# The next step's third level ahead of the keys' transposes and the output, in an attention kernel fused with two mixtures

## The edit

The list of slots is built so that within a slot the next step's level stands first and the keys' transposes and the output behind it. The place of y's transposes (TRX) in their slot stays what it was, as nothing stood in that slot yet when they were put in. The order in which the attention's tasks take the three banks changes with the list.

```diff
         for j in range(STEPS_T + 1):
             level = n - 4 * j + AHEAD
-            if level == LEVELS:
-                tasks += [(TRK, j, 0), (YOUT, j, 0)]
-        for j in range(STEPS_T + 1):
-            level = n - 4 * j + AHEAD
             if 0 <= level < LEVELS:
                 tasks.append((LVL, j, level))
             if level == 0:
...
             if level == LEVELS:
-                slots[at(n) + 2].insert(0, (TRX, j, 0))
+                slots[at(n) + 2].append((TRX, j, 0))
+        for j in range(STEPS_T + 1):
+            level = n - 4 * j + AHEAD
+            if level == LEVELS:
+                tasks += [(TRK, j, 0), (YOUT, j, 0)]
         for j in range(STEPS_T):
             level = n - 4 * j + AHEAD
             if level == LEVELS:
                 tasks.append((SCALE, j, 0))
```

## What the kernel has to compute

```python
for t in range(S):                                   # attention with a decaying state, S = 768, D = 48
    state = alpha[:, :, t, :, None] * state + np.einsum('bhd,bhe->bhde', k[:, :, t], v[:, :, t])
    y[:, :, t] = np.einsum('bhd,bhde->bhe', q[:, :, t], state)
x = y.transpose(0, 2, 1, 3).reshape(3072, 384)
x = (1 / (1 + np.exp(-(x @ w_gate))) * (x @ w_val)) @ w_out            # 384 -> 1536 -> 384
for e in range(4):                                                     # 384 -> 1024 -> 384, by domain
    out += p[:, e:e + 1] * (np.maximum(x @ w1[e], 0) @ w2[e])
```

## Baseline

| What | Measured |
|---|---|
| time, median of 3 | 1361.83 us |
| the profiled execution: time, span | 1360.53 us, 1358.6 us |
| TensorE busy (matmul) | 1340.8 us, 99% of the span |
| TensorE weight loads | 1241.7 us, 91% |
| VectorE, ScalarE, GpSimd busy | 851.2, 737.7, 964.3 us |
| TensorE in the chain that ended last | 91% |
| TensorE's waits from 60 to 115 us (the first tile) | 1.3 us in 4 waits |
| TensorE's waits from 115 to 553 us (the rest of the attention) | 1.1 us in 2 waits |
| weight loads for keys' transposes (L773), 60 to 553 us | 68, four to a step |

### Profiler output for the unedited kernel

One profiled execution on the slowest core, in us unless ns is written; L12 is line 12 of the kernel. 1 busy time (PEld: TensorE's weight loads), 2 busy tenths in 40 slices (PEclk: granted clock), 3 DMA queues, 4 the chain that ended last, 5 costly groups with the idle time before them and its releaser, 6 DMA issues.

```text
span 1358.6 us, 33183 instructions
## 1 busy us (share of the span) xinstructions
PE 1340.8 (99%) x12834; PEld 1241.7 (91%) x12834; DVE 851.2 (63%) x1362; ACT 737.7 (54%) x1502; POOL 964.3 (71%) x925
## 2 busy tenths in 40 slices
PE   7999999999999999999999999999999999999999
PEld 6899999999999999998999999999989999999998
DVE  8986656465655556245666666657665656666666
ACT  6655545464555545346555555555655555555552
POOL 6775546465554557388898989887987787877772
PEclk9999999999999999999999999999999999999999
DMA  9431312222131221002111010101030101010001
GB/s 331 127 113 57 113 57 92 78 81 89 57 112 57 92 75 40 13 12 71 35 32 39 24 46 23 47 23 46 24 116 24 47 24 47 23 37 32 23 12 70
DMA packets 42424, 83.72 MB, mean 62 GB/s; under 512 B 5824, under 2 KB 31168, under 8 KB 42304
## 3 DMA queue, kind: packets, MB, share of 16 engines
q1 hardware_dynamic: 42304, 82.01, 18.7%
HBM read 77.28 MB, written 4.72 MB: 60 GB/s over the span
## 4 chain that ended last, share of the span: by engine, by line
PE 91%; DVE 3%; DMA 1%; issue 1%; ACT 1%; POOL 1%; SPq 0%; POOLq 0%; DVEq 0%; ACTq 0%
PE PS L927 29%; PE PS L916 24%; PE PS L822 21%; PE PS L832 10%; PE PS L756 2%; PE PS L789 1%; PE PS L785 1%; DVE KQ L1252 1%; PE PS L768 1%; DMA KQ<-in_qka 1%; PE PS L803 1%; PE PS L773 0%; PE PS L798 0%; DMA V<-in_v 0%; PE PS L760 0%
## 5 line engine op out<-in xcount | busy, mean ns | idle before, releaser
L1537 DVE SCALAR_TENSOR_TENSOR acc<-PS,prob,acc 128x384 f32<-128x384 f32 x360 | 221.7, 616 | 209.0 <-PE PS L927 209.0
L1022 ACT ACTIVATE QX<-KQ 48x256 f32<-48x256 f32 x288 | 120.8, 420 | 96.8 <-DVE KQ L1252 80.9
L1154 ACT ACTIVATE mixed<-PS 128x512 f32<-128x512 f32 x192 | 112.5, 588 | 89.8 <-PE PS L916 89.1
L1252 DVE TENSOR_TENSOR KQ<-KQ,TOT 112x512 f32<-112x512 f32 (+1 forms) x126 | 124.3, 1008 | 34.3 <-PE PS L768 18.2
L1379 DVE TENSOR_TENSOR hid<-PS,hid 128x384 f32<-128x384 f32 x96 | 53.2, 554 | 117.1 <-PE PS L822 104.7
L1182 ACT ACTIVATE mixed<-mixed 128x512 f32<-128x512 f32 x192 | 118.3, 616 | 0.0
L1621 POOL TENSOR_TENSOR hs1l<-hid,hs1h 128x384 fp32r<-128x384 f32 x48 | 58.4, 1218 | 69.0 <-ACT hs1h L1041 69.0
L1621 POOL TENSOR_TENSOR hs0l<-hid,hs0h 128x384 fp32r<-128x384 f32 x48 | 55.4, 1154 | 66.5 <-ACT hs0h L1041 66.4
L1181 ACT ACTIVATE H_1h<-mixed 128x512 fp32r<-128x512 f32 x32 | 20.3, 634 | 130.9 <-DVE mixed L1511 130.9
L1037 ACT ACTIVATE hid<-PS 128x384 f32<-128x384 f32 x96 | 47.2, 491 | 59.3 <-PE PS L822 54.5
L1588 POOL TENSOR_TENSOR row<-row 128x384 f32<-128x384 f32 x24 | 24.9, 1037 | 75.4 <-DMA V<-in_v 75.4
(11 more groups left out here) (536 smaller groups left out, 4998.1 us busy)
## 6 DMA issues: line engine op xcount, KB each, us to landing
row<-in_rows SPq DMA_DIRECT2D x24, 768.0 KB, 4.4
KQ<-in_qka SPq DMA_DIRECT2D x24, 672.0 KB, 4.8
rawA<-in_w SPq DMA_DIRECT2D x32, 384.0 KB, 3.0
rawB<-in_w SPq DMA_DIRECT2D x32, 384.0 KB, 3.1
V<-in_v SPq DMA_DIRECT2D x24, 384.0 KB, 4.8
out_y<-acc SPq DMA_DIRECT2D x24, 192.0 KB, 2.4
raw<-in_w_gate SPq DMA_DIRECT2D x3, 768.0 KB, 14.6
raw<-in_w_val SPq DMA_DIRECT2D x3, 768.0 KB, 12.5
```

The lines of the kernel that those rows point to most:

```text
L1022: done = nc.scalar.activation(QX[p][rows, :, g, :].rearrange("d a (n t) -> d a n t", t=2 << level), right, ACT.Copy)
L1154: nc.scalar.activation(mixed[:, COPIED[g], :], PS[:, hidden_banks[HIDDEN[g]], :], ACT.Copy).then_inc(copied, 1)
L1252: dve.tensor_tensor(x, x, y, ALU.mult).then_inc(kq_ready[p], 1)
L1537: dve.scalar_tensor_tensor(out=to, in0=result, scalar=weight, in1=to, op0=ALU.mult, op1=ALU.add).then_inc(acc_ready, 1)
```

## Measured

Change in run time: +0.22%.

The kernel with the change took 1364.12 us (median of 14 runs, 1363.55 to 1364.79) against 1360.83 us for the kernel before on the same chip (14 runs, 1360.04 to 1361.91): 3.3 us slower by the medians. The ratio of the times is 1.0022, 95% interval 1.0016 to 1.0029; a ratio here is not the quotient of two medians and can differ from it by up to 0.0005. The granted clock of TensorE was 1.000 in 13 of the 14 runs of the kernel after and 0.999 in the other, so the clock is not what made it slower.

What follows compares the result with a forecast made beforehand. The prediction took TensorE to bound the kernel where the change acts. It set 4.4 us for extra changes of kind against 0.8 us given back, net 3.6 us slower, and forecast 1365.2 us, range 1361.2 to 1367.4.

Steps and rivals of the forecast that it cites:

- TensorE bounds the kernel here: In the attention TensorE is almost never idle, waiting 1.3 us in the first tile and 1.1 us later; its own stream counts.
- The price of a pair of changes: Two more switches between whole-array and 32-column matmuls per step with transposes: 0.26 us each, 4.4 us over 17 steps.
- an entry (0.10 us): Dense matmul to a level: next start after 0.27 us, against 0.17 us to the transposes, so 0.10 us more.
- a leaving (0.16 us): After a level, the second whole-array matmul starts 0.29 us behind the first, against a 0.17 us pitch: 0.16 us lost.
- Steps without transposes: The four or so attention steps without the keys' transposes were to gain and lose nothing.
- What the earlier level gives back: Vector engine gets the level 2.4 us earlier; up to 1.3 us of TensorE's column waits may go; 0.8 us net taken off.
- The new wait that was feared: First tile: the third level is needed about 2 us sooner, which may cost 0.5 us of new waits.
- The strongest way to the other side: Pipeline hides the changes of kind; only the earlier level counts, removing both stretches' waits: about 1359.8 us; no separate chance given.

## Looking back

### Why the prediction was right

**The main cause.** The keys' transposes use the whole array, as the dense groups do; levels and output use tiles of 32 columns. Before, the transposes lean on the dense matmuls in front of them. With the level put ahead of them they stand between two tiled tasks, and TensorE goes from whole to tiled and back once more in each of 17 slots. One such pair costs 0.24 us: from the last dense matmul in front of a slot to the second one behind it took 2.73 us before and 2.96 us after. Added over the 17 slots, without one new wait that one of them holds, this is 4.0 us, somewhat more than the 3.3 us measured (1360.83 to 1364.12 us, ratio 1.0022, 1.0016 to 1.0029) and the 3.6 us between the profiled spans; what gives a little back is below. That it is the number of changes of kind and not the level's place is shown by orders that part the two: with the transposes between output and level, and the level last as before, the kernel took 1.0026 times the time before (1.0016 to 1.0036); with the level first and the transposes last, against the dense matmuls, 0.9996 (0.9987 to 1.0005); with transposes, level, output 0.9997 (0.9988 to 1.0006). In all these orders the tasks in the middle that make the two extra changes are transposes; other work on the whole array was not tried there.

**TensorE bounds the kernel here.** Right. The prediction read 1.3 and 1.1 us of waits in the attention's two stretches and concluded that only TensorE's own stream counts. With the new order on TensorE alone, and the vector and scalar engines and the banks as before, the kernel was as slow as with the whole change: 1.0024 (1.0015 to 1.0033).

**The price of a pair of changes.** Forecast 0.26 us a step, 4.4 us in 17 steps, from an entry (0.10 us) and a leaving (0.16 us) read at other slots; measured 0.24, 4.0 us in all. The parts fell elsewhere than it put them. From a dense matmul the level starts after 0.26 us, where the transposes started after 0.18. The four transposes, with tiled work on both sides, take 0.54 us where they took 0.48 with dense work in front. From the start of the last output piece to what follows it takes 0.29 us when that is dense and 0.17 when it is the level. Added in the one slot: 0.08 + 0.06 + 0.12 = 0.26, less 0.01 each for the level (0.40 to 0.39), the output and the second dense start, makes the 0.23 measured there. So the price of the pair could be read from neighbours in the old trace, though the loss is spread over three places and the prediction had it in two; that the two sums lie so close (0.26 and 0.24) is partly luck.

The Trainium skill, page "TensorEngine Tiling (Array Packing)", section "Key Properties", says that changing the tiling mode, and not just the tile, drains TensorE. The traces here agree in direction: output to level and level to output, both tiled by 32 columns, can be exchanged for 0.02 to 0.03 us of difference in the three slots that hold nothing else, and dense to transposes, both whole, goes on at 0.18 us against a pitch of 0.17. That the array drains at such a change is the page's word; the runs show only the time. By that page alone no price could be given; the 0.24 us are this kernel's.

**Steps without transposes cost next to nothing.** The prediction put them at nothing; the three such slots took 7.02 us in all before and 7.10 after.

**What the earlier level gives back.** The mechanism exists, but the size was wrong, and here the prediction was lucky. The forecast let up to 1.3 us of waits for the scalar engine's columns go, let 0.5 us of new ones come, and took off 0.8 us. Of the four old waits three (0.66, 0.22 and 0.15 us) stayed as they were, and one of 0.26 us went. That one does hang on the level coming early on all engines: with the level last it is there (0.31 us), with the new order on TensorE alone it is 0.61 us. The vector engine takes the level up 2.1 us sooner, where 2.4 had been forecast. The new wait that was feared is there too, 0.45 us before the third level in the first tile. So waits for columns cost 0.2 us more and gave nothing back on balance. What brought the time down was something that the prediction had not counted on: a wait of 0.55 us for GpSimd's share of the hidden layer went. It went also in the order with the level last, so it is not owed to the earlier level; why it went was not tested. The scalar engine's idle time in front of the columns fell from 96.8 to 55.8 us, but TensorE had never waited for most of that.

4.0 + 0.45 - 0.26 - 0.55 is 3.6 us, as much as the spans differ, but that sum is not complete. TensorE is already 0.3 us late at 60 us, ahead of the touched slots; small shifts between the slots give back 0.2 us; and behind the attention a wait of 0.41 us for the vector engine at 1004 us is gone in the kernel after, and is there (0.5 us) with the order output, transposes, level. The forecast's own terms, added to the 1361.83 us that it started from, make 1365.4 and not 1365.2 us.

**The strongest way to the other side,** that the changes of kind hide behind the pipeline, did not come about: the trace shows them as gaps between the starts of matmuls, in every order with four of them.

### What to carry to other kernels

When TensorE is the bound and small tiled matmuls are slipped between dense groups, count in each slot how often the stream goes between whole-array and tiled work, and put the transposes, which use the whole array, against the dense group on either side; here both ends were equally good (1360.83 us in front, 1360.69 us behind). An order that lets another engine start about 2 us sooner is worth only the waits of the bounding engine that it removes, and those are read one by one, at their place, before they are counted. A cost of a quarter of a microsecond does not appear in a table of waits; it appears as the distance between the starts of two dense matmuls around the slot.

### What the runs showed that was not expected

The same four transposes cost by their neighbours: 0.48 us between dense matmuls and output, 0.46 us between output and dense matmuls (0.37 to the first dense start, and 0.09 more than the pitch to the second), but 0.54 us between level and output and 0.53 us between output and level. Part of the time lost at a border thus shows one matmul later than the border: after tiled work the second dense matmul starts 0.28 to 0.29 us behind the first, in each order that has tiled work there, against 0.17 in the stream. And tiled work of other shapes and operands, level to output and back, is no such border: exchanging the two in a slot without transposes made it 0.02 to 0.03 us longer.
